# The experts' first layer from fp32 products to split fp32r products, with joined high and low parts

### What is the reference?

```python
def _moe_ref(x, w_a, w_b, w_out):
    a = x @ w_a
    b = x @ w_b
    return (a * b @ w_out).astype(np.float32)

def _moe2_ref(x, w_gate, w1, w2):
    N, D = x.shape                      # 1536 tokens, 512
    E = w_gate.shape[1]                 # 8 experts, w1 512 x 1024, w2 1024 x 512
    cap = N // E                        # 192 tokens per expert
    flat = (x @ w_gate).flatten()
    order = np.argsort(-flat)
    assigned, counts = -np.ones(N, int), np.zeros(E, int)
    for idx in order:
        tok, e = int(idx) // E, int(idx) % E
        if assigned[tok] >= 0 or counts[e] >= cap:
            continue
        assigned[tok] = e
        counts[e] += 1
    out = np.zeros((N, D))
    for e in range(E):
        mask = assigned == e
        h = np.maximum(x[mask] @ w1[e], 0.0)
        out[mask] = h @ w2[e]
    return out

def reference(...):
    x = attention(q, k, v)              # windowed, with sinks; 2 x 8 heads x 768 x 64
    x = x.reshape(B * S, H * D)
    return _moe2_ref(_moe_ref(x, w_a, w_b, w_out), w_gate, w1, w2)
```

### What does the change do?

The first layer no longer multiplies fp32 by fp32. The gathered rows are kept as high and low part side by side (xg, 192 + 192 columns), w1 as a high part (w1h, one buffer, ScalarE) and a low part (w1l, VectorE, in the place of w1 itself). One product of w1h with all 384 columns and one of w1l with the 192 high ones replace one fp32 product of 192 columns. VectorE adds the two halves of the bank in place (`h2_sum`, `h2_sum_rest`) before the relu. The hidden tiles have one buffer instead of two. w2 of the second expert is loaded ahead of its w1, and the w2 splits of experts 1 to 7 on ScalarE go between the relus of the expert before. GpSimd issues gather(2) ahead, and waits for w1's low part before the second half of its own split. The splits of the first two steps of w_a and w_b move to other pairs of tiles of the attention. In the counting stage a pair of groups is counted at a time, with 12 or 13 w_out products ahead of it in place of 6 ahead of each group. Ahead of the experts, six fp32 products of 512 columns replace forty transposes of 128.

```diff
     GROUPS = NT * E
 
     Y_PLACES = 12
-    Y_FIRST, Y_PER_GROUP, Y_BETWEEN = 48, 6, 12
-    Y_AT_STAGE = [7, 6, 6, 12]
+    Y_FIRST, Y_PER_PAIR, Y_BETWEEN = 48, (12, 13), 13
+    Y_AT_STAGE = [7, 6, 6, 11]
     STAGES = [(256, 8), (32, 8), (4, 8), (1, 4)]
-    Y_ROUNDS = Y_FIRST + Y_PER_GROUP * TC * E + Y_BETWEEN
+    Y_ROUNDS = Y_FIRST + sum(Y_PER_PAIR) * TC * E // 4 + Y_BETWEEN
     Z_ROUNDS = -(-Y_ROUNDS // (3 * TY))
     COUNTS = (E - 1) * len(STAGES)
     PIECES = 4
     PIECE = 2 * KD * P // PIECES
-    HIGH_AT = {QT * j + 3: divmod(j, PIECES) for j in range(2 * PIECES)}
-    LOW_AT = {QT * j + 5: divmod(j, PIECES) for j in range(2 * PIECES)}
+    HIGH_AT = {5 * j + 10: divmod(j, PIECES) for j in range(2 * PIECES)}
+    LOW_AT = {5 * j + 12: divmod(j, PIECES) for j in range(2 * PIECES)}
...
                     store_y(z // NF - 1)
             load_w2(0)
             store_y(NY - 1)
-            for e in range(1, E):
+            load_w2(1)
+            load_w1(1)
+            for e in range(2, E):
                 load_w1(e)
                 load_w2(e)
...
                         out=out, out_offset=bass.IndirectOffsetOnAxis(ap=idx[rows, h, e:e + 1], axis=0),
                         in_=o_sb[e % 2][rows, h, :], in_offset=None).then_inc(o_stored[e % 2], 16)
 
-            def low_w2(e):
-                for j in range(4):
+            def low_w2(e, js):
+                for j in js:
                     at = slice(j * KF // 4, (j + 1) * KF // 4)
                     pool.wait_ge(w2h_done, 4 * e + j + 1)
                     if e >= 2:
             pool.wait_ge(y_stored, 16 * NT)
             gather(0)
             gather(1)
-            low_w2(0)
-            low_w2(1)
+            low_w2(0, range(4))
+            gather(2)
+            pool.wait_ge(w1l_done, 2 * KD)
+            low_w2(1, range(4))
             for e in range(E):
-                if e + 2 < E:
-                    gather(e + 2)
                 scatter(e)
                 if e + 2 < E:
-                    low_w2(e + 2)
+                    low_w2(e + 2, range(2))
+                if e + 3 < E:
+                    gather(e + 3)
+                if e + 2 < E:
+                    pool.wait_ge(w1l_done, KD * (e + 3))
+                    low_w2(e + 2, range(2, 4))
             pool.wait_ge(o_stored[0], 32 * (E // 2))
             pool.wait_ge(o_stored[1], 32 * (E // 2))
 
...
                     act.wait_ge(yhl_done, z - 1)
                 act.activation(yhh[z % 2][:, :], hid[:, f, CY * c:CY * (c + 1)], ACT.Copy).then_inc(yhh_done, 1)
 
+            def high_w1(e, kk):
+                act.wait_ge(w1_in[e % 2], 16 * (e // 2 + 1))
+                if e == 0:
+                    act.wait_ge(yhl_done, W1_FIRST)
+                else:
+                    act.wait_ge(h2_ready, KF * e)
+                act.activation(w1h[:, kk, :], w1_sb[e % 2][:, kk, :], ACT.Copy).then_inc(w1h_done, 1)
+
             def y_copy(c):
...
-            def high_w2(e):
-                for j in range(4):
-                    act.wait_ge(w2_in[4 * (e % 2) + j], 16 * (e // 2 + 1))
-                    at = slice(j * KF // 4, (j + 1) * KF // 4)
-                    if e >= 2:
-                        act.wait_ge(o_ready, e - 1)
-                        act.wait_ge(w2l_done, 4 * (e - 1))
-                    act.activation(w2h[e % 2][:, at, :], w2_raw[e % 2][:, at, :], ACT.Copy).then_inc(w2h_done, 1)
-
-            def xgT_copy(e):
+            def high_w2(e, j):
+                act.wait_ge(w2_in[4 * (e % 2) + j], 16 * (e // 2 + 1))
+                at = slice(j * KF // 4, (j + 1) * KF // 4)
                 if e >= 2:
-                    act.wait_ge(h2_ready, KF * (e - 1))
+                    act.wait_ge(o_ready, e - 1)
+                    act.wait_ge(w2l_done, 4 * (e - 1))
+                act.activation(w2h[e % 2][:, at, :], w2_raw[e % 2][:, at, :], ACT.Copy).then_inc(w2h_done, 1)
+
+            def xg_high(e):
+                if e >= 1:
+                    act.wait_ge(h2_ready, KF * e)
                 act.wait_ge(xg_ready, e + 1)
-                act.activation(xgT[e % 2][:, 0:2, :], XG_[0][:, 0:2 * CAP].rearrange("p (k t) -> p k t", k=2),
-                               ACT.Copy).then_inc(xg_outA, 1)
-
-            high_w2(0)
-            xgT_copy(0)
+                for kk in range(KD):
+                    if kk >= 2:
+                        act.wait_ge(xg_outV, KD * e + kk - 1)
+                    act.activation(xg[:, kk, 0:CAP], XG_[kk % 2][:, kk // 2 * CAP:(kk // 2 + 1) * CAP],
+                                   ACT.Copy).then_inc(xg_outA, 1)
+
+            for j in range(4):
+                high_w2(0, j)
+            xg_high(0)
             for e in range(E):
                 for f in range(KF):
                     n = e * KF + f
-                    act.wait_ge(h2_ready, n + 1)
-                    if e >= 2 and f == 0:
-                        act.wait_ge(o_ready, e - 1)
-                        act.wait_ge(rest_ready, e - 1)
-                        act.wait_ge(h2l_done, KF * (e - 1))
-                    act.activation(hT_rest[e % 2][:, f, :], H2_[n % 4][:, FIRST:CAP], ACT.Relu).then_inc(h2r_done, 1)
-                    act.activation(hTh[e % 2][:, f, :], H2_[n % 4][:, 0:FIRST], ACT.Relu).then_inc(h2h_done, 1)
+                    act.wait_ge(h2_added, n + 1)
+                    if e >= 1 and f == 0:
+                        act.wait_ge(o_ready, e)
+                        act.wait_ge(rest_ready, e)
+                        act.wait_ge(h2l_done, KF * e)
+                    act.activation(hT_rest[:, f, :], SUM_REST[n % 4], ACT.Relu).then_inc(h2r_done, 1)
+                    act.activation(hTh[:, f, :], SUM[n % 4], ACT.Relu).then_inc(h2h_done, 1)
+                    if e == 0 and f >= KF - 4:
+                        high_w2(1, f - (KF - 4))
+                    if f % 2 == 1 and 1 <= e < E - 1:
+                        high_w2(e + 1, f // 2)
                 if e + 1 < E:
-                    xgT_copy(e + 1)
-                    high_w2(e + 1)
+                    xg_high(e + 1)
+                    for kk in range(KD):
+                        high_w1(e + 1, kk)
                 act.wait_ge(o_ready, e + 1)
                 if e >= 2:
...
                     link(dve.scalar_tensor_tensor(out=sat[:, 0:m, :], in0=CNT[:, 0:m * E].rearrange(
                         "p (m e) -> p m e", m=m), scalar=float(CAP), in1=grid, op0=ALU.is_ge, op1=ALU.mult))
                     link(dve.tensor_reduce(cut[:, :], sat[:, 0:m, :].rearrange("p m e -> p e m"), AX.X, ALU.max))
+            def low_w1(e, kk):
+                dve.wait_ge(w1h_done, KD * e + kk + 1)
+                dve.tensor_tensor(w1l[e % 2][:, kk, :], w1_sb[e % 2][:, kk, :],
+                                  w1h[:, kk, :].bitcast(F32), ALU.subtract).then_inc(w1l_done, 1)
+
...
                                          in1=idx_f[rows, h, 1, :], op0=ALU.mult, op1=ALU.add).then_inc(idx_ready, 1)
 
 
-            def xgT_copy(e):
-                if e >= 2:
-                    dve.wait_ge(h2_ready, KF * (e - 1))
-                dve.wait_ge(xg_ready, e + 1)
-                dve.tensor_copy(xgT[e % 2][:, 2:4, :], XG_[1][:, 0:2 * CAP].rearrange("p (k t) -> p k t", k=2)
-                                ).then_inc(xg_outV, 1)
-
-            xgT_copy(0)
+            def xg_low(e):
+                for kk in range(KD):
+                    dve.wait_ge(xg_outA, KD * e + kk + 1)
+                    dve.tensor_tensor(xg[:, kk, CAP:2 * CAP], XG_[kk % 2][:, kk // 2 * CAP:(kk // 2 + 1) * CAP],
+                                      xg[:, kk, 0:CAP].bitcast(F32), ALU.subtract).then_inc(xg_outV, 1)
+
+            def h2_sum(m):
+
+                dve.wait_ge(h2_ready, m + 1)
+                both = H2_[m % 4][:, 0:2 * CAP].rearrange("p (a t) -> p t a", a=2)
+                dve.tensor_reduce(SUM[m % 4], both[:, 0:FIRST, :], AX.X, ALU.add).then_inc(h2_first, 1)
+
+            def h2_sum_rest(m):
+
+                both = H2_[m % 4][:, 0:2 * CAP].rearrange("p (a t) -> p t a", a=2)
+                dve.wait_ge(h2_first, m + 1)
+                dve.tensor_reduce(SUM_REST[m % 4], both[:, FIRST:CAP, :], AX.X, ALU.add).then_inc(h2_added, 1)
+
+            def h2_low(m):
+                dve.wait_ge(h2h_done, m + 1)
+                if m >= KF and m % KF == 0:
+                    dve.wait_ge(o_ready, m // KF)
+                dve.scalar_tensor_tensor(out=hTl[:, m % KF, :], in0=SUM[m % 4], scalar=0.0,
+                                         in1=hTh[:, m % KF, :].bitcast(F32), op0=ALU.max,
+                                         op1=ALU.subtract).then_inc(h2l_done, 1)
+
+            for kk in range(1, KD):
+                low_w1(0, kk)
+            xg_low(0)
             for e in range(E):
                 for f in range(KF):
-                    m = e * KF + f
-                    dve.wait_ge(h2h_done, m + 1)
-                    if e >= 2 and f == 0:
-                        dve.wait_ge(o_ready, e - 1)
```

(94 more changed lines are left out.)

3 lines of the change are left out of this document (2 added, 1 removed).

### Where does the old version spend its time?

The page is one execution under the profiler, slowest core; times in us unless marked ns, Lnnn a source line. Parts: engine busy times, 40 slices in busy tenths (PEclk is TensorE's granted clock), DMA queues, the critical chain, the costliest instruction groups (busy, mean ns, idle before and its releaser), DMA issues.

```text
span 642.9 us, 13224 instructions
## 1 busy us (share of the span) xinstructions
PE 627.3 (98%) x4909; PEld 520.7 (81%) x4909; DVE 312.9 (49%) x1085; ACT 258.2 (40%) x639; POOL 317.0 (49%) x229
## 2 busy tenths in 40 slices
PE   8999999999999999999999999999789999999995
PEld 5666669989899899989977777777688889888894
DVE  5888882111134227725898997888611121112110
ACT  5898893233332332332332224222524442344330
POOL 7656563545455445445456551000087555865561
PEclk9999999999999999999999999999999999999998
DMA  8374232334454463445214151413469656875400
GB/s 275 100 274 149 77 92 67 99 104 124 148 161 122 130 188 109 130 116 183 68 34 148 51 180 34 149 50 126 155 232 361 235 198 219 301 271 195 167 25 24
DMA packets 76094, 94.35 MB, mean 147 GB/s; under 512 B 4448, under 2 KB 53888, under 8 KB 75392
## 3 DMA queue, kind: packets, MB, share of 16 engines
q1 hardware_dynamic: 73696, 86.82, 40.9%
q0 software_dynamic: 2048, 6.29, 3.2%
q10 hardware_dynamic: 288, 0.41, 0.2%
HBM read 87.16 MB, written 6.34 MB: 145 GB/s over the span
## 4 chain that ended last, share of the span: by engine, by line
PE 94%; DVE 2%; DMA 1%; issue 1%; POOL 0%; ACT 0%; POOLq 0%; DVEq 0%
PE bank L1230 15%; PE bank L1112 14%; PE bank L1326 13%; PE bank L1114 13%; PE bank L1113 13%; PE bank L1347 4%; PE bank L1038 4%; PE bank L1099 4%; PE bank L1058 4%; PE bank L1124 2%; PE bank L1273 1%; PE bank L1185 1%; PE bank L1104 1%; PE bank L1052 1%; PE bank L1311 1%; PE bank L1014 1%
## 5 line engine op out<-in xcount | busy, mean ns | idle before, releaser
L500 POOL TENSOR_TENSOR wl_ab<-raw_ab,wh_ab 128x1024 fp32r<-128x1024 f32 x46 | 110.1, 2393 | 117.0 <-ACT wh_ab L607 117.0
L1112 PE MATMUL bank<-xh,wh_ab 128*128 128x384 f32 x384 | 133.0, 346 | 0.0
L1114 PE MATMUL bank<-xh,wl_ab 128*128 128x384 f32 x384 | 128.7, 335 | 0.0
L1113 PE MATMUL bank<-xl,wh_ab 128*128 128x384 f32 x384 | 128.6, 335 | 0.0
L570 POOL TENSOR_TENSOR w2l<-w_raw,w2h 128x1024 fp32r<-128x1024 f32 x32 | 75.1, 2378 | 43.6 <-ACT w2h L721 43.5
L859 DVE TENSOR_TENSOR hid<-hid,bank 128x384 f32<-128x384 f32 x48 | 26.6, 554 | 127.0 <-ACT hid L621 127.0
L1326 PE MATMUL bank<-xgT,w_sb 128*128 128x192 f32 x512 | 86.4, 327 | 0.9 <-DVE xgT L986 0.9
L1326 PEld LDWEIGHTS bank<-xgT,w_sb 128*128 128x128 f32 x512 | 83.3, 190 | 2.0 <-issue 1.0
L621 ACT ACTIVATE hid<-bank 128x384 f32<-128x384 f32 x48 | 23.6, 492 | 150.1 <-PE bank L1114 150.1
L1112 PEld LDWEIGHTS bank<-xh,wh_ab 128*128 128x128 f32 x384 | 72.0, 188 | 8.9 <-issue 8.3
L837 DVE TENSOR_SCALAR_CACHE_REDUCE ge<-lb,L 128x384 bf16<-128x384 f32 (+2 forms) x72 | 72.8, 1011 | 3.3 <-PE bank L1124 3.3
(11 more groups left out here) (143 smaller groups left out, 1016.3 us busy)
## 6 DMA issues: line engine op xcount, KB each, us to landing
w_sb<-in_moe_w_dram SPq DMA_DIRECT2D x8, 2048.0 KB, 8.0
w_raw<-in_moe_w_dram SPq DMA_DIRECT2D x32, 512.0 KB, 6.6
raw_ab<-in_moe_w_a_dram SPq DMA_DIRECT2D x48, 256.0 KB, 2.9
raw_ab<-in_moe_w_b_dram SPq DMA_DIRECT2D x48, 256.0 KB, 3.3
raw_out<-in_moe_w_out_dram SPq DMA_DIRECT2D x24, 256.0 KB, 2.6
lb<-logit_rows SPq DMA_DIRECT2D x4, 1536.0 KB, 6.6
v_sb<-in_v_dram SPq DMA_DIRECT2D x8, 384.0 KB
woT<-in_moe_w_outT_dram SPq DMA_DIRECT2D x1, 3072.0 KB, 10.8
```

What stands on the lines that cost most here:

```text
L500: pool.tensor_tensor(wl_ab[s % 2][:, :], raw_ab[s % 3][:, :], wh_ab[s % 2][:, :].bitcast(F32), ALU.subtract).then_inc(abl_done, 1)
L1112: pe.matmul(dst, lh, rh, start=first, stop=False)
L1113: pe.matmul(dst, lh, rl, start=False, stop=False)
L1114: return pe.matmul(dst, ll, rh, start=False, stop=last)
```

### How fast was the old version?

| what | value |
|---|---|
| time, median of 3 | 644.66 us |
| profiled execution: time, span | 644.6 us, 642.9 us |
| granted TensorE clock, mean | 0.997 |
| busy: TensorE, its weight loads | 98%, 81% of the span |
| busy: VectorE, ScalarE, GpSimd | 49%, 40%, 49% |
| the chain of waits: TensorE's share | 94% |
| first layer of the experts on that chain | 13% |
| w_out products on that chain | 15% |
| VectorE subtraction 128x768 (fp32r from fp32) | 952 ns |
| ScalarE, relu to the 64-row part, 128x64 | 224 ns |
| ScalarE, relu to the high part, 128x128 | 271 ns |
| TensorE's last w_out product to last row of y in memory | 460.4 to 465.6 us |
| first gathered row to first expert product | 465.9 to 471.8 us |
| first w_a product after a group of counts, start to the next start | 0.27 us |

### What happened to the run time?

Run time went down by 1.2%.

The changed kernel takes 636.85 us (median of four, 635.32 to 637.51) against 644.08 us (642.09 to 645.02) for the kernel before, timed beside it: the ratio is 0.9882, with a 95% interval of 0.9859 to 0.9905. A ratio here is estimated from all executions of both kernels, so it can differ by up to 0.002 from the quotient of the two medians beside it. Its profiled execution spans 635.2 us against 642.9. In the page after, VectorE is busy for 62% of the span instead of 49%, ScalarE for 46% instead of 40%; TensorE stays at 98%, with 92% of the chain.

The account below looks back on a forecast made before the run. TensorE was taken to bound the expert stage. From 644.7 us, about 7 for the experts and 1 for the counting came off, 0.5 for the first expert's split parts went back: 644.7 - 7.5 = 637 us, range 630 to 650.

Parts of the forecast that it names:

- the layer: Experts' first layer, fp32 products replaced by fp32r: net gain 0.9 us times eight experts, about 7 us.
- the counting: Counting stage: pairing the counts saves twelve switches of 0.1 us, 1 us.
- net gain of 0.9 us per expert: Expert stage: what remains of the cheaper first-layer products after waits; times eight, about 7 us.
- The saving: First layer on TensorE: 32 cheaper pairs save 1.4 to 2.2 us per expert, 11 to 18 us over eight.
- the loss: Expert stage: much of the gain given back, with a wait of 1 to 2 us per expert for w1's split.
- The price of a pair: First layer on TensorE: 384- plus 192-column fp32r products cost 0.25 to 0.28 us instead of 0.325.
- VectorE and ScalarE: First layer's hidden blocks: sums, low part, relus and w2 splits take 1.15 to 1.3 us per block, against TensorE's 1.0 to 1.1.
- The wait for w1's low part: During the second layer: fourth part lands near 11 us, needed near 10; a wait of 1 to 2 us per expert.
- The first expert: Start of the expert stage: the first expert's split parts cost 0.5 us.
- The clock products: Filler products ahead of the experts: they replace equal time, so no change.
- The rival with 690 us: First layer: 192-column fp32r takes 0.325 us, a pair 0.50, 5.6 us more per expert; no own chance, slower overall 0.20.
- The milder one: Expert stage: waits for w1's low part reach 4 us per expert, about 655 us; no own chance, slower overall 0.20.

### Why was the prediction right, and where its terms were wrong?

The forecast was 637 us, and 636.85 us was measured. The main cause is the one that it named: the experts' first layer is bound by TensorE, and one fp32 product of 192 columns (0.325 us) became one fp32r product of 384 columns and one of 192 (0.285 us together). The change without its other parts took 638.84 us against 644.26, a ratio of 0.9925; in a calm expert, one in which nothing stalls, the time from one expert to the next fell from 20.70 to 19.44 us, which is 32 x 0.040 us. That the forecast came so close is luck. It put the layer at 7 us and the counting at 1; alone they gave about 5 (5.4 by the medians, 4.8 by the ratio) and 2. And its net gain of 0.9 us per expert does not follow from its own terms: a saving of 1.4 to 2.2 us less a wait of 1 to 2 is -0.6 to 1.2 us, 0.3 in the middle, which would have made about 642 us. The saving was put too high and so was the loss, and the two errors cancelled.

- **The price of a pair** was put at 0.25 to 0.28 us, with the narrow product scaled to 0.08 to 0.11. It is 0.285: the 192 columns cost 0.112 us, measured with three such products in a row, where the joined 384 cost 0.173. The saving was 1.28 us per expert, under the forecast range of 1.4 to 2.2, and 10 us over eight experts instead of 11 to 18. With the low part's product widened to 384 columns the pair cost 0.346 us and the kernel 649.16.
- **VectorE and ScalarE**, which sum and relu each of the eight blocks of the layer in turn with TensorE, were put at 1.15 to 1.3 us per block. In a calm expert VectorE's first sums start 1.14 us apart (535.05, 536.19 and 537.32 us), which is TensorE's own 1.14 us per block: they kept up, and the last relu ended 1.4 us behind the first layer (544.13 us, from 542.77), not 2.5.
- **The wait for w1's low part** was put at 1 to 2 us for every expert, the fourth part landing near 11 us behind the first layer where it was needed near 10. In a calm expert it landed at 9.95 us (552.72 us, from 542.77), just before its product at 552.81, and TensorE lost less than 0.1 us. The forecast missed instead what happened once: in the third expert VectorE's subtraction ran into GpSimd's and took 3.77 us instead of 1.21. TensorE stood idle for 2.1 us and then ran over 3 us at a granted clock near 0.50, 4.2 us lost in all. With two pieces of GpSimd's work moved ahead that loss vanished and the kernel took 633.39 us. So this wait fell on one expert and not on all.
- **The counting** was put at 1 us, for twelve switches of 0.1. Alone it was worth 2.2 us (642.07 us against 644.26, 0.9949 to 0.9988 of it). The traces give 1.8 us up to the last counting product, nearly all of it from the switches, at about 0.14 us each; the seven w_out products that moved ahead of the choosing rounds cost as much there (1.6 us) as they saved in the rounds (1.7).
- **The first expert** was to lose 0.5 us by its split parts. Its first layer did take 0.5 us more than before (12.2 against 11.7), but not for that reason. In two runs in which the clock did not fall in it (the layer without the change's other parts, and the first expert's low part made by GpSimd) it took 10.4 us, 0.1 over a calm expert. The rest, about 1.7 us, went on a start at the granted clock of 0.50.
- **The clock products** were called a swap of equal time. With the transposes put back alone the kernel took 636.95 us, so that holds. That moving the attention's splits would change nothing was not said but assumed; alone they gave 0.9994 (0.9977 to 1.0010).
- **The rival with 690 us**, a narrow fp32r product as slow as the two-pass fp32 one, did not occur: 0.112 us against 0.325. The milder one, 655 us by waits of 4 us for every expert, named the right wait and occurred in one expert of eight.

What stays open is why the clock falls. In the profiled executions it fell to about 0.50 near 470 us, at the start of the first expert, in seven kernels; in four it did not fall there at all, and in two it fell sooner, among the filler products. Closing most of the gap ahead of it, from 1.4 to 0.39 us, did not hold it; narrow or wide filler made no difference. In the third expert it fell behind the idle 2.1 us of the changed kernel, but not behind the same idle time in the run with the layer alone (19.44 us of a calm expert became 23.66 and 21.99). Even the changed kernel alone ran at a mean clock of 0.992 to 0.998 from one execution to the next, and the one with 0.998 was the fastest (635.32 us). With the changed kernel's own products the first expert's first layer took 11.9 to 13.0 us with the fall and 10.4 without; with three unjoined products of 192 columns and the fall it took 15.2.

The Trainium skill, page FP8 and Floating Point Precision, section TensorE Precision Notes, says that true fp32 makes four passes through the array. The trace shows two records per product of 0.163 us each, 0.325 us in all. As an estimate from that page, four times 192 columns at 2.4 GHz would be 0.320 us, so the trace agrees in time, but it shows two records and not four.

### What carries over to other kernels?

Three fp32r products in place of an fp32 one pay by how wide they are: joining the high and low parts of the moving operand side by side (384 columns for 0.173 us) beat two separate products (2 x 0.112), and this alone made the difference between 0.285 us and 0.335 against fp32's 0.325. The price is work on the other engines, and what decided here was not their busy share but whether VectorE's subtractions, whose two inputs lie in SBUF, met GpSimd's: look at the longest duration of a group, not at its mean, since one of 3.77 us among thirty-two, the others at about 1.21, cost TensorE 4.2 us. Moving such work in time or to the other engine only helps if nothing on the chain stands where it lands: two pieces on GpSimd moved ahead gained 3.5 us, the first expert's subtractions moved to GpSimd lost 7 us, and held back on VectorE they gained nothing.

### What did the runs show of the hardware that was not expected?

- fp32r products at full clock started 0.112 us apart for 192 columns and 0.173 for 384: halving the columns saved 35% of the time, not half.
- The collision of VectorE with GpSimd hit short operations hardest. A 96-column f16 operation took 1.94 us beside GpSimd, 0.21 otherwise, and a gather issued by GpSimd 2.50 us beside VectorE's subtractions, 1.20 otherwise.
- Being first in line did not help: VectorE's subtraction of 3.77 us started at 504.20 us, GpSimd's second one only at 504.46, and yet GpSimd's ran through in 2.41 us and VectorE's ended 1.1 us behind it.
- Widening a product by 2.0 us per expert cost only 12 us over eight and not 16, since VectorE's subtraction for the third expert then came 2 us later and met GpSimd's for only 0.6 us.
